# Fade factors on 48 rows, and the first chunk's attention work one step later

## The edit

The fade factors are brought to 48 partitions in place of 41; the arithmetic still uses 41. In the first chunk only, all that belongs to the next chunk's attention is moved one step of the first block later, on TensorE, ScalarE and VectorE. Its last group then runs in the second block, behind the first three products. Weight pieces 3 and 4 are subtracted one step earlier on VectorE. Two steps at the chunk's end (the state's high part and the normalisers) run one step of the second block later. The order in which loads are issued and the order in which ScalarE splits the pieces stay as they are.

```diff
+E_ROWS = 48
-        e_s = sb("e_s", [EN, 2, HQ * L])
+        e_s = sb("e_s", [E_ROWS, 2, HQ * L])
-        lo_beside1 = [[], [3], [4], [5], [6], [7], [8], []]
+        lo_beside1 = [[3], [4], [], [5], [6], [7], [8], []]
+        def opening(c):
+            return isinstance(c, int) and c == 0
+        def lag(c):
+            return 1 if opening(c) else 0
...
# SyncE
-                sp.dma_start(e_s[:, slot, :], e_d[c, k].partition_broadcast(EN)).then_inc(e_in[slot], 16)
+                sp.dma_start(e_s[:, slot, :], e_d[c, k].partition_broadcast(E_ROWS)).then_inc(e_in[slot], 16)
...
# TensorE, hidden_pair
-                if keeping and (i == 1 or isinstance(c, int) and c == 0):
-                    keep(c + 1, i - 1)
+                if keeping and opening(c):
+                    if i >= 2:
+                        keep(c + 1, i - 2)
+                elif keeping and i == 1:
+                    keep(c + 1, 0)
# TensorE, body
-                        if more and not ahead:
-                            attend(c + 1, i - 1, True)
-                    elif more:
+                        if more and not ahead and i > lag(c):
+                            attend(c + 1, i - 1 - lag(c), True)
+                    if more and i == lag(c):
                         scores_ready(c + 1, 0)
                         for h in range(HQ):
                             score(c + 1, 0, h)
+                if opening(c):
+                    keep(c + 1, QUADS - 2)
                 block1_out(c, AB_TILES - 1)
-                if more:
+                if opening(c):
+                    attend(c + 1, QUADS - 2, True)
+                elif more:
...
                 for j in range(M_TILES):
                     hidden_triple(c, j)
+                    if opening(c) and j == 0:
+                        keep(c + 1, QUADS - 1)
+                        attend(c + 1, QUADS - 1, False)
...
# ScalarE, body
-                    if more:
-                        q_hi(c + 1, i)
-                        k_hi(c + 1, i)
+                    if more and i >= lag(c):
+                        q_hi(c + 1, i - lag(c))
+                        k_hi(c + 1, i - lag(c))
...
-                    if more:
-                        quad_acts(c + 1, i)
+                    if more and i >= lag(c):
+                        quad_acts(c + 1, i - lag(c))
...
+                if opening(c):
+                    q_hi(c + 1, QUADS - 1)
+                    k_hi(c + 1, QUADS - 1)
+                    quad_acts(c + 1, QUADS - 1)
...
-                    if more and j == 0 and not final(c + 1):
+                    if more and j == lag(c) and not final(c + 1):
                         c_hi(c + 1)
...
# VectorE, body: weigh, evacuate, q_lo, k_lo and update_state go by q = i - lag(c) in place of i
-                if more:
+                if opening(c):
+                    weigh(c + 1, QUADS - 2)
+                    evacuate(c + 1, QUADS - 3)
+                    q_lo(c + 1, QUADS - 1)
+                    k_lo(c + 1, QUADS - 1)
+                    update_state(c + 1, QUADS - 2)
+                elif more:
...
-                if more:
+                if opening(c):
+                    weigh(c + 1, QUADS - 1)
+                    evacuate(c + 1, QUADS - 2)
+                elif more:
...
                     hidden_lo(c, AB_TILES + j)
+                    if opening(c) and j == 0:
+                        update_state(c + 1, QUADS - 1)
+                        evacuate(c + 1, QUADS - 1)
...
-                    if more and j == 1:
+                    if more and j == 1 + lag(c):
                         normalisers(c + 1)
```

More of the change, by code:

```diff
@@ L894, in hidden_pair @@
                     n = 2 * i + side
-                    if side == 1 and keeping and i > 1 and not (isinstance(c, int) and c == 0):
+                    if side == 1 and keeping and i > 1 and not opening(c):
                         keep(c + 1, i - 1)
@@ L1398, in evacuate @@
                 dve.wait_ge(s["attended"], n + 1)
-                dve.tensor_tensor(e_s[:, slot, :], tbank[0:EN, :], e_s[:, slot, :], ALU.mult).then_inc(s["faded"], 1)
+                dve.tensor_tensor(e_s[0:EN, slot, :], tbank[0:EN, :], e_s[0:EN, slot, :], ALU.mult).then_inc(s["faded"], 1)
                 wait(dve, y_out[slot], 32 * ((c - 1) * (QUADS // 2) + k // 2))
                 dve.wait_ge(s["faded"], split(n) + 1)
-                dve.tensor_tensor(y_t[r0:r0 + EN, :], e_s[:, slot, :], ybank[0:EN, :], ALU.add).then_inc(s["evacuated"], 1)
+                dve.tensor_tensor(y_t[r0:r0 + EN, :], e_s[0:EN, slot, :], ybank[0:EN, :], ALU.add).then_inc(s["evacuated"], 1)
             def normalisers(c):
@@ L1559, in body @@
                 for i in range(AB_TILES):
[L1560 to L1563, removed]
-                    if more:
-                        q_lo(c + 1, i)
-                        k_lo(c + 1, i)
+                    q = i - lag(c)
+                    if more and q >= 2:
+                        weigh(c + 1, q - 1)
+                        evacuate(c + 1, q - 2)
+                    if more and q >= 0:
+                        q_lo(c + 1, q)
+                        k_lo(c + 1, q)
                     if isinstance(c, int) and c == i == 0:
                         product_lo(1)
-                    if more and i >= 1 and not final(c + 1):
-                        update_state(c + 1, i - 1)
+                    if more and q >= 1 and not final(c + 1):
+                        update_state(c + 1, q - 1)
                     hidden_mult(c, i)
-                    if more and i == 0:
+                    if more and q == 0:
                         if not final(c + 1):
```

## What the kernel has to compute

```python
# attention: q, k, v, o_gate (4, 8, 768, 40); for every position t
m_new = maximum(f[t] + m, i[t])
f_stab, i_stab = exp(f[t] + m - m_new), exp(i[t] - m_new)
C = f_stab * C + i_stab * outer(v[t], k[t])        # state, 40 x 40 for each head
n = f_stab * n + i_stab * k[t]
y[t] = sigmoid(o_gate[t]) * (C @ q[t]) / maximum(abs(n @ q[t]), 1)
# x = y as 3072 tokens x 320
x = ((x @ w1) * (x @ w2) @ w3) @ w_out             # 1024 hidden
out = maximum(maximum(x @ w1, x @ w2), x @ w3) @ w_out   # second block, 768 hidden
```

## Baseline

| | before |
|---|---|
| median of three runs | 670.19 us |
| profiled execution, its own time | 673.6 us |
| its span in the profile | 671.9 us |
| TensorE busy (PE) | 659.9 us, 98% |
| VectorE busy (DVE) | 420.8 us, 63% |
| ScalarE busy (ACT) | 291.5 us, 43% |
| GpSimd busy (POOL) | 129.2 us, 19% |
| chain that ended last, TensorE's share | 87% |
| chain that ended last, DMA's share | 5% |

### One profiled run, no edit

How to read it: one execution, slowest core, us unless ns; L and a number is a source line. 1 busy time by engine, 2 the same in 40 slices (tenths; PEclk the granted TensorE clock), 3 DMA queues, 4 the chain that set the end, 5 groups by cost and what they waited for, 6 DMA issues and landing times.

```text
span 671.9 us, 10882 instructions
## 1 busy us (share of the span) xinstructions
PE 659.9 (98%) x3427; PEld 546.2 (81%) x3427; DVE 420.8 (63%) x691; ACT 291.5 (43%) x585; POOL 129.2 (19%) x165
## 2 busy tenths in 40 slices
PE   8999799999999999999999999999999999999997
PEld 5798688777888888888888888888888888888785
DVE  7689598765766746677755678755567745422423
ACT  1677455642644432654432555432555422322211
POOL 4543233433122002132003032102032100000000
PEclk9999799999999999999999999999999999999999
DMA  7988666555466135455225355226355221100001
GB/s 230 277 252 254 151 164 173 149 159 167 142 148 159 48 112 143 119 148 144 69 97 159 117 133 151 82 76 170 93 140 145 80 65 37 39 1 0 1 1 39
DMA packets 54469, 81.21 MB, mean 121 GB/s; under 512 B 6154, under 2 KB 29898, under 8 KB 54434
## 3 DMA queue, kind: packets, MB, share of 16 engines
q1 hardware_dynamic: 53906, 80.06, 42.7%
q10 hardware_dynamic: 528, 0.70, 0.3%
HBM read 69.96 MB, written 7.55 MB: 115 GB/s over the span
## 4 chain that ended last, share of the span: by engine, by line
PE 87%; DMA 5%; SPq 2%; DVE 2%; issue 1%; ACT 1%; POOL 0%; DVEq 0%; ACTq 0%; POOLq 0%
PE ring L751 51%; PE acc L751 23%; PE ybank L751 6%; PE sbank L751 4%; PE tbank L751 3%; DMA c_st<-c_first 1%; SPq L537 1%; DMA vn_s<-in_vn 1%; DMA stage<-in_wout 1%; DMA w1o_raw<-in_wout 1%; SPq L528 1%; DMA xT<-r_d 0%; DMA c_st<-c_part 0%; ACT gm L1095 0%; POOL decay_s L706 0%
## 5 line engine op out<-in xcount | busy, mean ns | idle before, releaser
L751 PE MATMUL ring<-x1T,mx_hi 128*128 128x512 f32 x432 | 151.6, 392 | 0.8 <-ACT left L1095 0.5
L751 PE MATMUL ring<-xT,ab_hi 128*128 128x512 f32 x384 | 139.4, 404 | 0.0
L1095 ACT ACTIVATE gm<-hid 128x512 fp32r<-128x512 f32 x84 | 53.1, 632 | 173.6 <-DVE hid L1478 113.7
L1459 DVE TENSOR_TENSOR gm<-hid,gm 128x512 fp32r<-128x512 f32 x84 | 70.5, 840 | 59.5 <-ACT gm L1095 59.0
L751 PE MATMUL acc<-gm,wp 128*128 128x512 f32 x384 | 98.1, 398 | 0.4 <-DVE gm L1459 0.4
L751 PEld LDWEIGHTS ring<-x1T,mx_hi 128*128 128x128 f32 x432 | 81.0, 188 | 19.9 <-ACT left L1095 1.3
L706 POOL TENSOR_TENSOR decay_s<-decay_s,causal 128x512 f32<-128x512 f32 x38 | 54.7, 1439 | 213.7 <-DMA decay_s<-phi_d 205.7
L1095 ACT ACTIVATE left<-ring 128x512 f32<-128x512 f32 x84 | 50.1, 596 | 90.8 <-PE ring L751 90.8
L751 PEld LDWEIGHTS ring<-xT,ab_hi 128*128 128x128 f32 x384 | 72.9, 190 | 14.4 <-ACT xT L1095 0.2
L751 PEld LDWEIGHTS acc<-gm,wp 128*128 128x128 f32 x384 | 70.9, 188 | 16.3 <-issue 0.5
L751 PE MATMUL ring<-x1T,mx_lo 128*128 128x512 f32 x216 | 84.1, 389 | 0.0
(11 more groups left out here) (182 smaller groups left out, 958.0 us busy)
## 6 DMA issues: line engine op xcount, KB each, us to landing
qk_s<-in_qkT SPq DMA_DIRECT2D x40, 480.0 KB, 7.0
decay_s<-phi_d SPq DMA_DIRECT2D x38, 256.0 KB, 4.2
vn_s<-in_vn SPq DMA_DIRECT2D x48, 84.0 KB, 4.5
w_raw<-in_w3T SPq DMA_DIRECT2D x7, 512.0 KB, 5.0
e_s<-e_d SPq DMA_DIRECT2D x40, 82.0 KB
y_d<-y_t SPq DMA_DIRECT2D x40, 80.0 KB
out_y<-stage SPq DMA_DIRECT2D x11, 256.0 KB, 2.2
xT<-r_d SPq DMA_DIRECT2D x35, 80.0 KB
```

Of the source, the lines that this page charges most:

```text
L751: return pe.matmul(o, l, r, start=start, stop=stop)
L1095: return act.activation(o, i, ACT.Copy)
L1459: dve.tensor_tensor(gm[:, i % 2, 1, :], hid[:, i % 2, :], f32(gm[:, i % 2, 0, :]), ALU.subtract).then_inc(s["gm_ok"], 1)
```

## Expected

TensorE, busy 98% of the span, was taken to bound the kernel. 670.2 - 7.1 + 7 + 2.5 + 1.5 + 1 gave about 675 us, range 667.0 to 681.0, with 0.60 on slower by over 0.5%.

## Timing with the edit

The edit cost 2.1% of the run time.

The changed kernel takes 684.93 us (median of four runs, 683.56 to 685.43), the kernel before 670.78 us beside it. The ratio is 1.0206, 95% interval 1.0179 to 1.0232: slower by 2.1%, or 14.2 us.

A forecast was written before the change was run, and what follows sets the result against it.

The forecast's parts named there:

- piece 10 with its slow stretch: End of first block: TensorE stops 5 us, second block's first product loses about 2 us, lower clock may cost 2.5 us.
- What is removed, 7.1 us: First chunk: TensorE's 4.18 us wait for the stacked state and about half of 5.80 us at half clock go.
- The wider fade loads are off TensorE's path; at best they shorten other loads.: Fade factor loads on 48 rows: claimed not to delay TensorE; no term of their own in the sum.
- Piece 10: a stop of 5 us: First block's end: load queued behind group 5; a chain of about 8 us against some 3 us of matmuls stops TensorE.
- The 2 us added for ScalarE's `left` copy: Second block's first product: group 7's factors, 1.3 us, stand ahead of that copy, so it loses about 2 us more.
- The clock drops again, 2.5 us: After TensorE's 5 us stop at weight piece 10: the clock may drop again, costing 2.5 us.
- Piece 5 has the same order in step 2: about 1.5 us.: First block, step 2: this weight piece's load also comes late behind an attention group, costing about 1.5 us.
- The later evacuation of group 7 holds back piece 13: 1 us.: Group 7 is evacuated later, which holds back weight piece 13 and costs 1 us.

## Afterwards

### Why the prediction was right about the side and wrong about the size

The prediction was 675.0 us, range 667 to 681, for a measured 684.93. The main cause of the slowdown is the one that it named: with the attention a step later, the loads of weight pieces that are queued behind an attended group are issued when ScalarE is already due to split them, and ScalarE, which works in order, holds back the next group's queries and keys. Splitting two of the pieces later on ScalarE, and nothing else, took the changed kernel from 684.93 to 674.92 us, 10.0 of the 14.2 us.

The step that failed is the pricing of two of the three late pieces. Pieces 5 and 13 were put at 1.5 and 1 us and cost 8.5 us (waits of 3.66, 0.29 and 2.81 us, and 1.7 us at a lower clock); piece 10 with its slow stretch was put at 9.5 us and cost 8.9. That is 5.4 of the 9.9 us by which the forecast missed.

- **What is removed, 7.1 us.** The kernel before waited 4.18 us for the stacked state and then ran 5.80 us at half clock. After the change that wait is gone. Right for the profiled execution, which lay 2.8 us above its kernel's median; when the 48 rows alone removed the same wait, the medians gained 5.2 us.
- **"The wider fade loads are off TensorE's path; at best they shorten other loads."** Wrong, and the larger lesson. The stacked state was one of those other loads. With 48 rows alone the wait for it fell from 4.18 to 0.37 us and the kernel took 665.66 us against 670.9. The move of the attention thus paid for a wait that the other half of the change removes at no cost: beside the kernel with 48 rows alone, the move costs some 19 us (684.93 less 665.66).
- **Piece 10: a stop of 5 us.** Measured 4.83 us. Right: the piece was there 3.7 us after its issue, where 4 was assumed. The 2 us added for ScalarE's `left` copy (part of the first block's result) behind it did not show, because the two delays overlap: the same stop had held up group 6's attention, which stands ahead of the second block's first product and ended at 129.6 us, and ScalarE's copies for that product were done by 128.1 us. At the 1.41 us that such an attention took at full clock (from 87.21) it would have ended near 128.4, an estimate, so the half clock is not the reason. A wait of 1.30 us just ahead, where the kept part of group 6 (its share in the next state) now directly follows its scores and has to wait for VectorE's weighting of them, was not in the sum. That these two nearly cancel is luck.
- **The clock drops again, 2.5 us.** Behind the 4.83 us wait 5.55 us ran at a clock of 0.50, about 2.8 us. Right.
- **"Piece 5 has the same order in step 2: about 1.5 us."** Mis-sized: a wait of 3.66 us, and 0.29 us for the piece's low part. The piece was issued at 78.03 but ScalarE could begin only at 83.64, 5.6 us later; its two halves took 2.00 us to issue alone.
- **"The later evacuation of group 7 holds back piece 13: 1 us."** Mis-sized: a wait of 2.81 us, and behind it 5.00 us at a clock of 0.66, about 1.7 us more. With that piece loaded ahead of group 7's stores, on top of the two later splits, ScalarE's wait for it went and the kernel took 672.91 in place of 674.92 us.

Over the two profiled executions the terms add up: 3.66 + 0.29 + 1.30 + 4.83 + 2.8 + 2.81 + 1.7 makes 17.4 us, the first block's output matmuls also began 1.0 us later (67.6 against 66.6 us), and less 7.1 us removed and 0.5 us of two small waits of before this is 10.8 us of the 11.8 us. The start of that block varied by as much among the other kernels' profiles (65.1 to 67.6 us), so the 1.0 us is not put down to the change. The other 2.4 us between the profiled executions and the medians are there because the profiled execution of before lay 2.8 us above its kernel's median and that of after only 0.5 us.

What stays open: why 41 rows with the move (685.03 us) take no longer than 48 rows with the move (684.93 us). With 41 rows piece 10's wait is 2.1 us longer and the 5.75 us behind piece 5's wait run at a clock of 0.70 in place of 1.00; against that the second block's wait is 1.0 us shorter with no slow stretch at 148 to 158 us (granted clock 1.00), and the first block's output matmuls began 1.6 us earlier (66.0 against 67.6). That these cancel was read from single traces and not tested apart. The smaller moves in the change (pieces 3 and 4 subtracted earlier, the state's high part and the normalisers later) were not undone by themselves, and the 7 us by which the kernel with both repairs (672.91 us) stays above the one with 48 rows alone (665.66 us) are explained only in part, by 5.8 us of remaining waits against 1.2.

### What to carry to other kernels

When a step of work is moved later, list every load that is issued behind a wait on that step, and every engine that takes such a load in a fixed place of its order: the load moves with the step, the engine's place does not. Before moving work away from a late transfer, look at what stands ahead of it in its queue; here seven more rows in the transfers ahead did what the move was made to do. And a wait put down to a short instruction is followed back along that engine's order to the first row with a long idle time before it.

### What the runs showed of the hardware that was not expected

More bytes landed sooner. A broadcast to 48 partitions (96 KB) landed in 2.5 us, and the 84 KB values loads around it in 2.5 us; with 47 partitions (94 KB) those values loads took 4.8 us and with 41 (82 KB) 4.5 us, and the 480 KB query and key loads 7.7 and 7.0 us against 4.6. The Trainium skill's page DMA: Bandwidth & Descriptors (section on why a DMA increments its semaphore by 16) has the rule of the largest divisor up to 16, by which these three are spread over 16, 1 and 1 engines. The landing times here agree, 2.5 us against 4.8 and 4.5; how many engines moved the rows no run shows.

The length of a wait alone did not tell whether the clock fell. After the 3.66 us wait of the changed kernel it stayed at 1.00; after a wait of 3.69 us in the kernel with the move alone the next 5.75 us (85.25 to 91.00) ran at 0.70; and with two pieces split later a wait of 2.20 us was followed by 6.00 us at 0.76 (118 to 124).

VectorE's subtractions, 0.69 us as a rule, took 1.60 to 2.36 us in four places of the changed kernel (117.40, 123.98, 138.41 and 148.91 us), each time while a GpSimd addition or subtraction of 1.3 to 1.9 us, begun a little earlier, ran beside it. All four ended 0.54 us after that GpSimd operation did, as if most of the subtraction had stood still until then. One of them, 1.79 us, lay on the chain behind piece 10, and one of 2.14 us, which ended 0.55 us after its GpSimd neighbour, on the wait of 2.20 us that was left with two pieces split later.
